# A channel mixer's first matrix product, done as seven half-size products

## Chip, cores and metric

One core of a Trainium2 chip. The metric is the device time of one execution in microseconds (us); lower is better. The kernel runs everything in one launch, from the inputs in HBM to the output in HBM.

## What is computed

Three layers follow each other on two batches of 768 tokens with 512 features: attention within clusters (8 heads of 64), a first mixer with a gate, and a second mixer. The change is in the last part of the second mixer:

```python
def _moe2_ref(x, w_tok1, w_tok2, w_ch1, w_ch2) -> np.ndarray:
    xt = x.transpose(0, 2, 1)
    h = np.maximum(xt @ w_tok1, 0.0) @ w_tok2
    u = x + h.transpose(0, 2, 1)
    h2 = np.maximum(u @ w_ch1, 0.0) @ w_ch2
    return (u + h2).astype(np.float32)
```

`u` is 768x512 for each batch, `w_ch1` 512x1536, `w_ch2` 1536x512. The token mixer is the line with `h`, the channel mixer the line with `h2`.

## The kernel before

Features lie on the 128 partitions and tokens along the free axis, so `xt` holds eight tiles (two batches, four groups of 128 features) of 768 tokens. A block is 384 tokens of one batch; there are four. There is no scheduler: each engine's program is written out by hand in the order of its function, and semaphores (`wait_ge`, `then_inc`) tie them. Work is done in this order: attention in eight pair steps (0 to about 300 us of the span), the first mixer block by block (to about 467 us), then the token mixer, then the channel mixer.

Every float32 product is split in a high and a low part. `passes` (lines 1081 to 1083) issues three matmuls for each 128x128 piece of weights: high weights by high data, high weights by low data, low weights by high data. All three accumulate in one PSUM bank of 384 columns. So every operand needs two tiles before TensorE may use it: a high one (a copy rounded to fp32r) and a low one (the operand less the high one).

Who makes these parts around the change:

- Weights come through `stage`, two slots of 128x1536, by SyncE's queue (line 329). GpSimd's `cut` makes the high part (line 453), and for `w_ch2` the low part as well (line 620). VectorE's `cut_low` makes the low part of the token weights and of `w_ch1` (line 1446). The tiles are `t1h`/`t1l`, `t2h`/`t2l`, `c1h`/`c1l`, `c2h`/`c2l`.
- In the token mixer ScalarE keeps high parts (`x2h`, line 842, and `h1h`, line 849, `keep_h1`), VectorE the low ones (`x2l`, line 1467, and `h1l`, line 1472, `h1_low`) and adds the product to `xt` (line 1479, `add_tokens`). TensorE does `token_up(b)` and `token_down(b)` for batch 0, then for batch 1.
- For the channel mixer ScalarE makes `uh` (line 853) and VectorE `ul` (line 1484, `u_low`). Those of the first block are made between the two halves of the token mixer: in VectorE's program `u_low(0)` stands ahead of `h1_low(1)`, on which TensorE's last part of the token mixer, `token_down(1)`, waits.

The channel mixer is a loop of four blocks on TensorE (`channels`). In each, 12 output tiles of `u @ w_ch1` rotate over the four banks of `ps_s`, each tile four steps of contraction by three passes (144 matmuls). ScalarE makes `h2h` (line 859) and VectorE `h2l` (line 1490) of each. Then four output tiles of the second product use two banks of `ps_v`, each 12 steps by three passes (144 matmuls). VectorE adds `xt` (line 1497) into `result`, and SyncE stores it.

Of the kernel before, what the change touches and what calls it, by code (L numbers as in the profile page):

```python
# [36 lines left out]
C = 16  # L37
# [33 lines left out]
def build(nc, q_t, k_t, v, centroids, mu_k, mu_r, w_k, w_v, w_r, w_tok1, w_tok2, w_ch1, w_ch2, out_t):  # L71
# [76 lines left out]
    early.close()  # L148


    c1h = sb(top, "c1h", [P, PPB, F2], F32R)
    c1l = sb(top, "c1l", [P, PPB, F2], F32R)
    x2_scope = ExitStack()
    x2h = sb(x2_scope, "x2h", [P, KC, DM], F32R)
    x2l = sb(x2_scope, "x2l", [P, KC, DM], F32R)
    x2_scope.close()
    h2l = sb(top, "h2l", [P, NF2, HALF], F32R)
    sb(top, "gap", [P, 2 * KC * DM - NF2 * HALF])
    t1l = sb(top, "t1l", [P, KC, FT], F32R)
    c2h = sb(top, "c2h", [P, NF2, DM], F32R)  # L160
    c2l = sb(top, "c2l", [P, NF2, DM], F32R)
    h1_scope = ExitStack()
    h1h = sb(h1_scope, "h1h", [P, NFT, DM], F32R)
    h1l = sb(h1_scope, "h1l", [P, NFT, DM], F32R)
    h1_scope.close()
    result = sb(top, "result", [P, PPB, HALF])
    sb(top, "gap2", [P, 2 * NFT * DM - PPB * HALF])
    uh = sb(top, "uh", [P, PPB, HALF], F32R)
    ul = sb(top, "ul", [P, PPB, HALF], F32R)
    tok_scope = ExitStack()  # L170
    t1h = sb(tok_scope, "t1h", [P, KC, FT], F32R)
# [43 lines left out]
    h1_ready = sem("h1_ready"); h1h_done = sem("h1h_done"); h1l_done = sem("h1l_done")  # L215
    h_ready = sem("h_ready"); u_done = sem("u_done"); uh_done = sem("uh_done"); ul_done = sem("ul_done")
    c_ready = sem("c_ready"); h2h_done = sem("h2h_done"); h2l_done = sem("h2l_done")
    y_ready = sem("y_ready"); result_done = sem("result_done"); out_done = sem("out_done")


# [7 lines left out]
                       wvh[:, t * n:(t + 1) * n, :], wvl[:, t * n:(t + 1) * n, :]))  # L228
    pieces.append(([(w_tok1.rearrange("(s p) t -> p s t", p=P), 0)], t1h[:, :, :], t1l[:, :, :]))
    pieces.append(([(w_tok2.rearrange("(t p) s -> p t s", p=P), 0)], t2h[:, :, :], t2l[:, :, :]))  # L230
    for t in range(PPB):
        pieces.append(([(w_ch1[t * P:(t + 1) * P, :], 0)], c1h[:, t, :], c1l[:, t, :]))
    for t in range(4):
        n = NF2 // 4
        pieces.append(([(w_ch2[t * n * P:(t + 1) * n * P, :].rearrange("(f p) d -> p f d", p=P), 0)],
                       c2h[:, t * n:(t + 1) * n, :], c2l[:, t * n:(t + 1) * n, :]))
    N_W1, N_WV = PPB, PPB + 4
    N_TOK, N_C1, N_C2 = N_WV + 2, N_WV + 6, N_WV + 10

# [74 lines left out]
    def _(sp):  # L314
# [117 lines left out]
        def store(j):  # L432
            for t in range(PPB):
                sp.wait_ge(result_done, GIVEN + j * PPB + t + 1)
                sp.dma_start(out_t[j, t, :, :], result[:, t, :]).then_inc(out_done, 16)

        with sp.Fori(0, NBLK) as j:
            store(j)
        sp.wait_ge(out_done, 16 * GIVEN + 16 * NBLK * PPB)


# [1 line left out]
    def _(pool):  # L443
# [169 lines left out]
        def cut(n):  # L613

            _, hi, lo = pieces[n]
            pool.wait_ge(stage_in[n % 2], landed(n))
            high(hi, staged(n, hi)).then_inc(w_hi, 1)
            if n < N_W1 or n >= N_C1:
                pool.wait_ge(w_hi, n + 1 if n < N_W1 else n + 1 - (N_WV - N_W1))
# [27 lines left out]
    def _(act):
# [203 lines left out]
        def u_high(j):  # L851
            for t in range(PPB):
                act.activation(uh[:, t, :], tokens(j, t), ACT.Copy).then_inc(uh_done, 1)


        def channels(j, more):
            for f in range(NF2):
                act.wait_ge(c_ready, NF2 * j + f + 1)
                act.activation(h2h[:, f, :], ps_s[:, f % 4, 0:HALF], ACT.Relu).then_inc(h2h_done, 1)  # L859
            if more:  # L860
                act.wait_ge(u_done, 2 * PPB * B)
                u_high(j + 1)
# [12 lines left out]
    @block.tensor
    def _(pe):
# [330 lines left out]
        with pe.Fori(0, NBLK) as j:
            channels(j)


    @block.vector
    def _(dve):
# [268 lines left out]
        def u_low(j):  # L1481
            for t in range(PPB):
                dve.wait_ge(uh_done, PPB * j + t + 1)
                dve.tensor_tensor(ul[:, t, :], tokens(j, t), f32(uh[:, t, :]), ALU.subtract).then_inc(ul_done, 1)


        def channels(j, more):
            for f in range(NF2):
                dve.wait_ge(h2h_done, NF2 * j + f + 1)
                dve.scalar_tensor_tensor(out=h2l[:, f, :], in0=ps_s[:, f % 4, 0:HALF], scalar=0.0, in1=f32(h2h[:, f, :]),  # L1490
                                         op0=ALU.max, op1=ALU.subtract).then_inc(h2l_done, 1)
            if more:
                u_low(j + 1)
            for o in range(PPB):
                dve.wait_ge(y_ready, PPB * j + o + 1)
                dve.wait_ge(out_done, 16 * GIVEN + 16 * PPB * j)
                dve.tensor_tensor(result[:, o, :], tokens(j, o), ps_v[:, o % 2, 0:HALF], ALU.add).then_inc(result_done, 1)  # L1497
# [51 lines left out]
```

## Time and profile before

| what | value |
|---|---|
| three runs, us | 702.11, 701.67, 708.86; median 702.11 |
| the profiled execution | 707.74 us, of which the span from first to last instruction is 706.0 |
| mean granted clock of TensorE in it | 0.981 |
| TensorE matmuls busy | 685.3 us of the span, 3765 instructions |
| VectorE, ScalarE, GpSimd busy | 373.4, 302.4, 213.1 us |
| last us of the token mixer, start of the channel mixer | about 503 us of the span |

The profile is one execution. Its times count from the first instruction; what lies around the span is 1.74 us. A matmul's shown duration is longer than the distance to the next one, since matmuls are pipelined, so the pace of TensorE is read from distances and not from durations.

### The profile page before, as it was taken

To read this page: it belongs to the slowest core of one execution; us is meant where nothing else is said; L and a number is where in the kernel's file an instruction comes from. 1 tells how busy PE (TensorE), PEld (TensorE's weight loads), DVE (VectorE), ACT (ScalarE), POOL (GpSimd) and SP (SyncE) were. 2 spreads that over 40 slices of the span, in tenths; PEclk is the share of its full clock that TensorE was granted. 3 is DMA by queue.
4 is the path that set the end of the run, shared out by engine and by line. 5 is a ranking of instruction groups with operands and counts; after the bars stand their busy time and mean duration, and the time that the engine had idled before them with its cause. 6 is when DMAs were issued, how large, how long until landed. Compare 5 with 4: busy or idle time off the path is not lost.

```text
span 706.0 us, 10916 instructions
## 1 busy us (share of the span) xinstructions
PE 685.3 (97%) x3765; PEld 630.2 (89%) x3765; DVE 373.4 (53%) x661; ACT 302.4 (43%) x637; POOL 213.1 (30%) x177
## 2 busy tenths in 40 slices
PE   9789999999999999999999999999999999999998
PEld 6477888888888887789999999988999999999998
DVE  4746587778778877975762534457321230230210
ACT  2535777676777776873361524211120120120210
POOL 7654766656665749100000000249000000000000
PEclk7879999999999999999999999999999999999999
DMA  7250717162542603030000000252000000000000
GB/s 227 71 154 1 176 27 202 29 173 72 130 107 50 146 12 120 30 123 28 0 0 0 0 0 1 89 181 89 1 1 24 22 0 33 11 0 33 11 11 33
DMA packets 29953, 42.69 MB, mean 60 GB/s; under 512 B 15328, under 2 KB 18144, under 8 KB 29920
## 3 DMA queue, kind: packets, MB, share of 16 engines
q1 hardware_dynamic: 29920, 42.28, 21.1%
q8 instruction: 17, 0.28, 0.2%
q14 instruction: 16, 0.13, 0.1%
HBM read 22.61 MB, written 3.15 MB: 36 GB/s over the span
## 4 chain that ended last, share of the span: by engine, by line
PE 82%; DVE 7%; issue 4%; POOLq 2%; ACT 2%; DMA 2%; POOL 1%; DVEq 0%; SPq 0%; ACTq 0%
PE ps_s L1081 8%; PE ps_s L1082 8%; PE ps_s L1083 8%; PE ps_v L1082 8%; PE ps_v L1081 8%; PE ps_v L1083 8%; PE ps_v L975 8%; PE ps_s L951 4%; PE ps_x L927 4%; PE ps_s L952 4%; PE ps_s L883 2%; DVE halfmax L1294 2%; PE ps_v L968 2%; PE ps_x L1081 2%; PE ps_x L1083 2%
## 5 line engine op out<-in xcount | busy, mean ns | idle before, releaser
L1294 DVE TENSOR_REDUCE halfmax<-ps_x 128x1 f32<-128x384 f32 x186 | 101.4, 553 | 59.9 <-PE ps_x L927 58.3
L582 POOL TENSOR_TENSOR plo<-whole,phi 128x768 fp32r<-128x768 f32 x42 | 76.6, 1824 | 70.0 <-ACT phi L694 69.0
L927 PE MATMUL ps_x<-k,q 128*128 128x384 f32 (+1 forms) x186 | 91.2, 493 | 4.1 <-DVE halfmax L1294 3.1
L859 ACT ACTIVATE h2h<-ps_s 128x384 fp32r<-128x384 f32 x48 | 23.6, 492 | 155.4 <-PE ps_s L1083 155.4
L975 PE MATMUL ps_v<-probs,vones 128*128 128x384 f32 x200 | 82.8, 501 | 0.1
L951 PE MATMUL ps_s<-q,k 128*128 128x384 f32 x192 | 71.3, 372 | 0.0
L1490 DVE SCALAR_TENSOR_TENSOR h2l<-ps_s,h2h 128x384 fp32r<-128x384 f32 x48 | 26.8, 557 | 74.6 <-ACT h2h L859 74.6
L952 PE MATMUL ps_s<-q,k 97*128 97x384 f32 (+1 forms) x192 | 65.8, 343 | 0.0
L1083 PE MATMUL ps_v<-h2h,c2l 128*128 128x384 f32 x192 | 64.2, 334 | 0.0
L1082 PE MATMUL ps_s<-ul,c1h 128*128 128x384 f32 x192 | 64.2, 334 | 0.0
L1082 PE MATMUL ps_v<-h2l,c2h 128*128 128x384 f32 x192 | 64.2, 334 | 0.0
L1081 PE MATMUL ps_s<-uh,c1h 128*128 128x384 f32 x192 | 64.2, 334 | 0.0
L1081 PE MATMUL ps_v<-h2h,c2h 128*128 128x384 f32 x192 | 64.2, 334 | 0.0
L1083 PE MATMUL ps_s<-uh,c1l 128*128 128x384 f32 x192 | 64.2, 334 | 0.0
L693 ACT ACTIVATE whole<-ps_s 128x384 f32<-128x384 f32 x84 | 41.6, 496 | 36.6 <-PE ps_s L952 36.0
L927 PEld LDWEIGHTS ps_x<-k,q 128*128 128x128 f32 (+1 forms) x186 | 36.5, 197 | 20.2 <-DVE halfmax L1294 8.0
L696 ACT ACTIVATE probs<-ps_s 128x384 f32<-128x384 f32 x100 | 44.6, 496 | 21.6 <-PE ps_s L952 20.9
L1497 DVE TENSOR_TENSOR result<-xt,ps_v 128x384 f32<-128x384 f32 x16 | 8.9, 555 | 82.9 <-PE ps_v L1083 82.9
L453 POOL TENSOR_SCALAR t1h<-stage 128x1536 fp32r<-128x1536 f32 x1 | 1.5, 1487 | 160.9 <-PE ps_x L1083 160.9
L1309 DVE RECIPROCAL sums<-sums 128x128 f32<-128x128 f32 x48 | 45.3, 944 | 0.0
L785 ACT ACTIVATE relu<-ps_s 128x384 f32<-128x384 f32 x32 | 15.8, 492 | 67.6 <-PE ps_s L1083 67.3
L975 PEld LDWEIGHTS ps_v<-probs,vones 128*128 128x128 f32 x200 | 36.8, 196 | 7.6 <-ACT sums L707 0.7
(185 smaller groups left out, 1711.3 us busy)
## 6 DMA issues: line engine op xcount, KB each, us to landing
stage<-in_w_ch SPq DMA_DIRECT2D x8, 768.0 KB, 4.5
k<-kh SPq DMA_DIRECT2D x28, 192.0 KB, 3.3
q<-qh SPq DMA_DIRECT2D x28, 192.0 KB, 3.5
qraw<-in_q_t SPq DMA_DIRECT2D x8, 384.0 KB, 4.5
kraw<-in_k_t SPq DMA_DIRECT2D x8, 384.0 KB, 5.1
vones<-in_v SPq DMA_DIRECT2D x16, 192.0 KB, 4.1
out_t<-result SPq DMA_DIRECT2D x16, 192.0 KB, 1.9
k<-kl SPq DMA_DIRECT2D x14, 192.0 KB, 3.9
```

The source lines that it names most:

```text
L582: pool.tensor_tensor(plo[k % 2][:, :], whole[k % 2][:, :], f32(phi[k % 2][:, :]), ALU.subtract).then_inc(plo_done, 1)
L693: act.activation(whole[n // 2 % 2][:, cols], score, ACT.Exp, scale=SCALE)
L696: op = act.activation(whole_probs(n, cut)[:, cols], score, ACT.Exp, scale=SCALE)
L927: pe.matmul(rough_bank(q, n), q1[i][h][r, t * P:(t + 1) * P], k1[i][h][r, half * HALF:(half + 1) * HALF], start=True, stop=True).then_inc( ...
L951: pe.matmul(dst, k2[i][h][:, keys], q2[i][h][:, q], start=True, stop=False)
L952: pe.matmul(dst, k1[i][h][r, keys], q1[i][h][r, q], start=False, stop=True).then_inc(scores_ready, 1)
L975: mm = pe.matmul(dst, vones[i][h][:, c, :], whole_probs(n, cut)[:, cols], start=(c == 0), stop=(c == KC - 1))
L1081: pe.matmul(dst, wh, xh, start=first, stop=False)
L1082: pe.matmul(dst, wh, xl, start=False, stop=False)
L1083: return pe.matmul(dst, wl, xh, start=False, stop=last)
L1294: dve.tensor_reduce(halfmax[:, n // 2, n % 2:n % 2 + 1], rough_bank(q, n), AX.X, ALU.max).then_inc(halfmax_ready, 1)
L1309: dve.reciprocal(sums[i][:, cols], sums[i][:, cols]).then_inc(recip_done, 1)
```

## The change

The product `u @ w_ch1` of a batch is cut in quarters: 256 of the 512 features and 384 of the 768 tokens on the side of `u`, 256 features and 768 outputs on the side of `w_ch1`. Instead of eight products of quarters there are seven, of sums and differences of quarters (Strassen's scheme in Winograd's form). The number of a product within its batch is `i`, and `g` counts them over both batches, 0 to 13. One product is six output tiles (`f`) in six PSUM banks, two steps of contraction, three passes: 36 matmuls.

- TensorE does all 14 products first and then the second product of all four blocks (`channels_out`), now into `ps_x`. Both are written out without a loop.
- The sums that the products go into are held in SBUF in `h2`, 12 tiles of 768 tokens for each batch. ScalarE copies product 0 there (`keep_product`); VectorE adds the others from PSUM (`add_product`): one add of 128x384 for each tile, two in products 2 and 4, 48 for a batch.
- SyncE loads the four quarters of `w_ch1` straight into the places where they are used (`c1s`), three of them when the last gate product is done, the fourth when the first mixer's last product is done. GpSimd makes four sums of quarters and all seven low parts (`c1_sum`, `c1_low`), in place over the quarters; ScalarE makes the seven high parts (`c1_high_part`).
- The data operand of a product is a quarter of `u` or a sum, `usum`. ScalarE makes its high part (`operand_high`), GpSimd its low part and the next sum (`operand_low`, `operand_sum`), except that VectorE makes those of products 0 and 1 and the sum for product 2.
- ScalarE makes the high parts of `w_ch2` (`c2_high_part`) and GpSimd the low ones, now during the products of the second batch.
- ReLU and the split into parts follow from `h2` in SBUF, of the first block during products 12 and 13, of each later block while the last output tile of the block before is computed. The result is added in place in `xt` and stored from there.

The core of the diff:

```diff
+        def product(g):
+
+            b, i = g // PRODUCTS, g % PRODUCTS
+            for f in range(HF2):
...
                 else:
-                    pe.wait_ge(u_done, 2 * PPB * B + f - 3)
-                for t in range(PPB):
-                    if f == 0:
-                        pe.wait_ge(ul_done, PPB * j + t + 1)
-                    w = slice(f * P, (f + 1) * P)
-                    mm = passes(ps_s[:, f % 4, 0:HALF], c1h[:, t, w], c1l[:, t, w], uh[:, t, :], ul[:, t, :],
-                                t == 0, t == PPB - 1)
+                    pe.wait_ge(sum_done, SUMS * past + SUM_OF[before] + f + 1)
+                if f == 0:
+                    pe.wait_ge(ul_done, g + 1)
+                    pe.wait_ge(c1_step, C1_MADE[i])
+                w = slice(f * P, (f + 1) * P)
+                for k in range(2):
+                    mm = passes(product_bank(f), c1w[i][0][:, k, w], c1w[i][1][:, k, w],
+                                uh[:, g % 2, k, :], ul[:, g % 2, k, :], k == 0, k == 1)
                 mm.then_inc(c_ready, 1)
...
+        c1_sum(1, a11, a21, MINUS)
+        pool.wait_ge(c1_in[2], 16)
+        pool.wait_ge(c1_step, 1)
+        c1_sum(2, a22, s3, MINUS)
+        pool.wait_ge(c1_step, 2)
+        c1_low(1, 2)
+        c1_low(0, 2)
         pool.wait_ge(v_ready, NBLK * PPB)
...
+        for g in range(2, PRODUCTS * B):
+            operand_low(pool, g)
+            if 1 <= (g + 1) % PRODUCTS <= 4:
+                operand_sum(pool, g + 1)
+            if 0 <= g - PRODUCTS - 2 < 4:
+                c2_low(N_C1 + g - PRODUCTS - 2)
...
+        c1_high_part(6)
+        operand_high(0)
+        operand_high(1)
         keep_h1(1)
...
         add_tokens(0)
-        u_low(0)
+        dve.wait_ge(u_done, 2 * PPB)
+        operand_low(dve, 0)
+        operand_sum(dve, 1)
+        operand_low(dve, 1)
+        operand_sum(dve, 2)
         h1_low(1)
         add_tokens(1)
```

New functions that it calls (an operand is 128x768 elements, `uh` and `ul` have two slots):

```diff
+    def operand_low(engine, g):
+        engine.wait_ge(uh_done, g + 1)
+        engine.tensor_tensor(ul[:, g % 2, :, :], operand(g // PRODUCTS, g % PRODUCTS), f32(uh[:, g % 2, :, :]),
+                             MINUS).then_inc(ul_done, 1)
+
+    def operand_sum(engine, g):
...
+        engine.wait_ge(ul_done, g)
+        engine.tensor_tensor(usum[:, :, :], first, second, op).then_inc(usum_done, 1)
...
+        def operand_high(g):
+            b, i = g // PRODUCTS, g % PRODUCTS
+            if g >= 2:
+                act.wait_ge(c_ready, HF2 * (g - 1))
+            if i in WHOLE_OPERANDS:
+                act.wait_ge(u_done, 2 * PPB * (b + 1))
+            else:
+                act.wait_ge(usum_done, 4 * b + i)
+            act.activation(uh[:, g % 2, :, :], operand(b, i), ACT.Copy).then_inc(uh_done, 1)
```

GpSimd's program before, from the token weights to its end (`t1h`, `t2h` are the token weights' high parts, `c1h` that of `w_ch1`, `c2h` and `c2l` the parts of `w_ch2`):

```order
L453 TENSOR_SCALAR t1h<-stage 128x1536
L453 TENSOR_SCALAR t2h<-stage 128x1536
L453 TENSOR_SCALAR c1h<-stage 128x1536 x4
L453 TENSOR_SCALAR c2h<-stage 128x1536
L620 TENSOR_TENSOR c2l<-stage,c2h 128x1536
```

The last two rows come four times in turn. GpSimd's program now, from the same place to the first operands (`c1s` are quarters of `w_ch1` and their sums, `c1w` the parts that TensorE reads, `h` high and `l` low, `usum` a sum of quarters of `u`):

```order
L508 TENSOR_SCALAR t2h<-stage 128x1536
L697 TENSOR_TENSOR c1s1l<-c1s0l,c1s2h 128x1536
L697 TENSOR_TENSOR c1s2l<-c1s3l,c1s1l 128x1536
L701 TENSOR_TENSOR c1w1l<-c1s1l,c1w1h 128x1536
L701 TENSOR_TENSOR c1w0l<-c1s0l,c1w0h 128x1536
L697 TENSOR_TENSOR c1s4l<-c1s2h,c1s3l 128x1536
L701 TENSOR_TENSOR c1w3l<-c1s3l,c1w3h 128x1536
L697 TENSOR_TENSOR c1s6l<-c1s5l,c1s2l 128x1536
L701 TENSOR_TENSOR c1w2l<-c1s2l,c1w2h 128x1536
L701 TENSOR_TENSOR c1w4l<-c1s4l,c1w4h 128x1536
L701 TENSOR_TENSOR c1w5l<-c1s5l,c1w5h 128x1536
L701 TENSOR_TENSOR c1w6l<-c1s6l,c1w6h 128x1536
```

Eleven TENSOR_TENSOR of 128x1536 stand where four TENSOR_SCALAR and four pairs stood. VectorE's program between the two halves of the token mixer, before (`xt` is the token update of batch 0, `h1l` the low part on which TensorE's last token product waits):

```order
L1467 TENSOR_TENSOR x2l<-ps_s,x2h 128x512 x4
L1479 TENSOR_TENSOR xt<-xt,ps_s 128x384 x8
L1484 TENSOR_TENSOR ul<-xt,uh 128x384 x4
L1472 SCALAR_TENSOR_TENSOR h1l<-ps_x,h1h 128x512 x2
L1479 TENSOR_TENSOR xt<-xt,ps_s 128x384 x8
```

And VectorE's program there now:

```order
L1619 TENSOR_TENSOR x2l<-ps_s,x2h 128x512 x4
L1631 TENSOR_TENSOR xt<-xt,ps_s 128x384 x8
L313 TENSOR_TENSOR ul<-xt,uh 128x768
L324 TENSOR_TENSOR usum<-xt 128x768
L313 TENSOR_TENSOR ul<-usum,uh 128x768
L324 TENSOR_TENSOR usum<-usum,xt 128x768
L1624 SCALAR_TENSOR_TENSOR h1l<-ps_x,h1h 128x512 x2
```

Four instructions on 128x384 have become four on 128x768, ahead of the same `h1l`. ScalarE's program at the same place now has seven high parts of weights and two operands around its token work (before, only the four `uh` stood between the last `x2h` and `h1h`):

```order
L936 ACTIVATE x2h<-ps_s 128x512 x4
L961 ACTIVATE c1w2h<-c1s2l 128x1536
L961 ACTIVATE c1w4h<-c1s4l 128x1536
L961 ACTIVATE c1w5h<-c1s5l 128x1536
L961 ACTIVATE c1w6h<-c1s6l 128x1536
L953 ACTIVATE uh<-xt 128x768
L953 ACTIVATE uh<-usum 128x768
L943 ACTIVATE h1h<-ps_x 128x512 x2
```

The other three high parts stand ahead of the first `h1h`.

## Rows read from the trace of the kernel before

**Rows 1.** The page: busy time, share and instructions of each engine; then the chain by engine.

```profile
PE 685.3 (97%) x3765; PEld 630.2 (89%) x3765; DVE 373.4 (53%) x661; ACT 302.4 (43%) x637; POOL 213.1 (30%) x177
...
PE 82%; DVE 7%; issue 4%; POOLq 2%; ACT 2%; DMA 2%; POOL 1%; DVEq 0%; SPq 0%; ACTq 0%
```

**Rows 2.** Stretch, each engine in turn: start:end length, busy (x instructions), clock, DMA share, GB/s.

```profile
503.30:553.40 50.10, 50.10 (x291) 50.10 (x290) 10.92 (x21) 7.55 (x16) 0.00 (x0) 1.00 0.04 13
```

**Rows 3.** Costliest groups: the first product's third pass; the second product's, channel mixer.

```profile
L1083 PE MATMUL ps_v<-h2h,c2l 128*128 128x384 f32 x192 | 64.2, 334 | 0.0
L1083 PE MATMUL ps_s<-uh,c1l 128*128 128x384 f32 x192 | 64.2, 334 | 0.0
```

**Rows 4.** Timeline, VectorE in the last block: start, length, instruction, idle before.

```profile
690.48 0.56 DVE L1497 TENSOR_TENSOR result<-xt,ps_v 128x384 f32<-128x384 f32 x1 [5.69 <-PE ps_v L1083]
...
702.97 0.56 DVE L1497 TENSOR_TENSOR result<-xt,ps_v 128x384 f32<-128x384 f32 x1 [5.69 <-PE ps_v L1083]
```

**Rows 5.** Timeline, GpSimd, from the last gate product to its end.

```profile
445.72 1.49 POOL L453 TENSOR_SCALAR t1h<-stage 128x1536 fp32r<-128x1536 f32 x1 [160.86 <-PE ps_x L1083]
...
456.59 1.48 POOL L453 TENSOR_SCALAR c1h<-stage 128x1536 fp32r<-128x1536 f32 x1 [7.95 <-DMA stage<-in_w_ch]
459.82 1.48 POOL L453 TENSOR_SCALAR c1h<-stage 128x1536 fp32r<-128x1536 f32 x1 [1.75 <-DMA stage<-in_w_ch]
...
484.00 3.54 POOL L620 TENSOR_TENSOR c2l<-stage,c2h 128x1536 fp32r<-128x1536 f32 x1
487.48 1.80 POOL L453 TENSOR_SCALAR c2h<-stage 128x1536 fp32r<-128x1536 f32 x1
489.37 3.69 POOL L620 TENSOR_TENSOR c2l<-stage,c2h 128x1536 fp32r<-128x1536 f32 x1
```

**Rows 6.** Timeline, VectorE, around the two halves of the token mixer.

```profile
451.99 1.76 DVE L1446 TENSOR_TENSOR t2l<-stage,t2h 128x1536 fp32r<-128x1536 f32 x1
...
467.55 0.55 DVE L1440 TENSOR_TENSOR xt<-gate,ps_v 128x384 f32<-128x384 f32 x1
...
484.14 2.11 DVE L1479 TENSOR_TENSOR xt<-xt,ps_s 128x384 f32<-128x384 f32 x4 [2.04 <-PE ps_s L1083]
486.84 7.10 DVE L1484 TENSOR_TENSOR ul<-xt,uh 128x384 fp32r<-128x384 f32 x4 [0.59 <-ACT uh L853]
493.86 1.36 DVE L1472 SCALAR_TENSOR_TENSOR h1l<-ps_x,h1h 128x512 fp32r<-128x512 f32 x2
```

**Rows 7.** Tile ul in 480:500: shortest, median and longest in ns; first and last start.

```profile
L1484 DVE TENSOR_TENSOR ul<-xt,uh x4: 546/1464/3855, 486.8 to 493.4; 128x384 fp32r<-128x384 f32 x4
```

**Rows 8.** Timeline, ScalarE at the same place; then TensorE from its last token_up(1) matmul.

```profile
486.29 1.77 ACT L853 ACTIVATE uh<-xt 128x384 fp32r<-128x384 f32 x4 [9.10 <-DVE xt L1479]
489.82 0.60 ACT L849 ACTIVATE h1h<-ps_x 128x512 fp32r<-128x512 f32 x1 [1.76 <-PE ps_x L1083]
...
493.47 0.39 PE L1083 MATMUL ps_x<-x2h,t1l 128*128 128x512 f32 x1
494.69 0.41 PE L1081 MATMUL ps_s<-t2h,h1h 128*128 128x384 f32 x1 [0.82 <-DVE h1l L1472]
```

**Rows 9.** Groups by form, whole span: what a copy or subtraction of each size takes.

```profile
L582 POOL TENSOR_TENSOR plo<-whole,phi 128x768 fp32r<-128x768 f32 x42 | 76.6, 1824 | 70.0 <-ACT phi L694 69.0 <-issue 1.0
L769 ACT ACTIVATE kh<-kraw 128x768 fp32r<-128x768 f32 x1 | 0.8, 844 | 0.0
L803 ACT ACTIVATE wvh<-stage 128x1024 fp32r<-128x1024 f32 x4 | 4.2, 1058 | 0.2 <-DMA stage<-in_w_v 0.2
```

**Rows 10.** Stretches with TensorE's pauses at the start: length, busy PE (x), clock last but two.

```profile
10.26:23.91 13.65, 12.28 (x53) 8.47 (x52) 7.85 (x17) 3.45 (x5) 8.60 (x11) 0.50 0.42 134
...
51.22:54.63 3.41, 0.79 (x7) 0.46 (x6) 3.34 (x5) 0.00 (x0) 2.63 (x2) 1.00 0.00 0
54.63:58.04 3.41, 3.41 (x10) 2.81 (x10) 1.06 (x3) 1.94 (x4) 0.00 (x0) 0.50 0.02 5
58.04:100.00 41.96, 41.43 (x233) 35.13 (x232) 27.74 (x55) 29.67 (x66) 26.00 (x23) 1.00 0.34 85
```

More of the change, by code:

```diff
@@ L54 @@
 X_GIVEN = 2
+HF2 = NF2 // 2
+PRODUCTS = 7
+MINUS, PLUS = ALU.subtract, ALU.add
 HEAD_GIVEN = 4
@@ L148, in build, with slots @@
     early.close()
-    c1h = sb(top, "c1h", [P, PPB, F2], F32R)
-    c1l = sb(top, "c1l", [P, PPB, F2], F32R)
+    def slots(first, last):
+        made, like = ExitStack(), ExitStack()
+        parts = [[sb(made, f"c1w{i}{n}", [P, 2, F2 // 2], F32R) for n in "hl"] for i in range(first, last)]
+        made.close()
+        whole = [[sb(like, f"c1s{i}{n}", [P, 2, F2 // 2]) for n in "hl"] for i in range(first, last)]
+        like.close()
+        return parts, whole
+    c1w, c1s = slots(0, 4)
+    c2w = [[sb(top, f"c2w{i}{n}", [P, NF2 // 4, DM], F32R) for n in "hl"] for i in range(4)]
     x2_scope = ExitStack()
@@ L155, in build @@
     x2l = sb(x2_scope, "x2l", [P, KC, DM], F32R)
+    t1l = sb(x2_scope, "t1l", [P, KC, FT], F32R)
     x2_scope.close()
[L157 to L169, printed above, removed]
+    second_h2 = sb(top, "second_h2", [P, NF2, S])
+    for all_of, more in zip((c1w, c1s), slots(4, PRODUCTS)):
+        all_of.extend(more)
+    h2w = [[sb(top, f"h2w{i}{n}", [P, 4, HALF], F32R) for n in "hl"] for i in range(3)]
+    uh = sb(top, "uh", [P, 2, 2, HALF], F32R)
+    ul = sb(top, "ul", [P, 2, 2, HALF], F32R)
     tok_scope = ExitStack()
+    h1h = sb(tok_scope, "h1h", [P, NFT, DM], F32R)
+    h1l = sb(tok_scope, "h1l", [P, NFT, DM], F32R)
+    sb(tok_scope, "gap", [P, 1536])
     t1h = sb(tok_scope, "t1h", [P, KC, FT], F32R)
@@ L865, in _ @@
+        keep_turned(0)
+        act.wait_ge(z_ready, NBLK * PPB)
+        act.wait_ge(c1_in[0], 16)
+        c1_high_part(0)
+        act.wait_ge(c1_step, 1)
+        c1_high_part(1)
+        act.wait_ge(c1_in[2], 16)
+        c1_high_part(3)
         keep_h1(0)
         keep_turned(1)
-        act.wait_ge(u_done, 2 * PPB)
-        u_high(0)
-        keep_h1(1)
-        with act.Fori(0, NBLK - 1) as j:
-            channels(j, True)
-        channels(NBLK - 1, False)
+        act.wait_ge(c1_step, 5)
@@ new lines, in _ @@
+        c1_high_part(2)
+        c1_high_part(4)
+        act.wait_ge(c1_in[3], 16)
+        c1_high_part(5)
+        act.wait_ge(c1_step, 7)
+        c1_high_part(6)
+        operand_high(0)
+        operand_high(1)
+        keep_h1(1)
+        for b in range(B):
+            keep_product(b)
+            for i in range(2, PRODUCTS + 2 if b < B - 1 else PRODUCTS):
+                operand_high(PRODUCTS * b + i)
+                if b > 0 and i < 6:
+                    c2_high_part(N_C1 + i - 2)
@@ L875, in _ @@
+        act.wait_ge(sum_done, SUMS)
+        for f in range(NF2):
+            if f % 4 == 0:
+                act.wait_ge(c_ready, HF2 * (PRODUCTS + 4 + f // 4 + 1))
+            relu_high(0, f)
+        for j in range(1, NBLK):
+            act.wait_ge(sum_done, SUMS * (j // 2 + 1))
+            for f in range(NF2):
+                relu_high(j, f)
     @block.tensor
@@ L1201, in channels @@
                     w = slice(o * P, (o + 1) * P)
-                    mm = passes(ps_v[:, o % 2, 0:HALF], c2h[:, f, w], c2l[:, f, w], h2h[:, f, :], h2l[:, f, :],
-                                f == 0, f == NF2 - 1)
+                    mm = passes(ps_x[:, o % 2, 0:HALF], c2w[f // 3][0][:, f % 3, w], c2w[f // 3][1][:, f % 3, w],
+                                h2w[f // 4][0][:, f % 4, :], h2w[f // 4][1][:, f % 4, :], f == 0, f == NF2 - 1)
+                    if o == PPB - 1 and f < NF2 - 1:
+                        mm.then_inc(h2_used, 1)
                 mm.then_inc(y_ready, 1)
-        pe.wait_ge(w_lo_dve, N_C1 - N_W1)
-        with pe.Fori(0, NBLK) as j:
-            channels(j)
+        for g in range(PRODUCTS * B):
+            product(g)
+        pe.wait_ge(w_lo_pool, N_W1 + N_C2 - N_C1)
+        for j in range(NBLK):
+            channels_out(j)
     @block.vector
@@ L1479, in add_tokens, with add_product, add @@
                 dve.tensor_tensor(u, u, ps_s[:, n % 4, 0:HALF], ALU.add).then_inc(u_done, 1)
[L1481 to L1497, printed above, removed]
+        def add_product(b, i, f):
+            at = SUMS * b
+            if i == 1:
+                dve.wait_ge(kept_done, HF2 * b + f + 1)
+            else:
+                dve.wait_ge(sum_done, at + SUM_OF[i])
+            dve.wait_ge(c_ready, HF2 * (PRODUCTS * b + i) + f + 1)
+            m = product_bank(f)
+            def add(to, a, x, op):
+                dve.tensor_tensor(to, a, x, op).then_inc(sum_done, 1)
+            x11, x12, x21, x22 = (corner(b, r, n, f) for r in range(2) for n in range(2))
+            if i == 1:
+                add(x22, x11, m, PLUS)
+            elif i == 2:
+                add(x12, x11, m, PLUS)
+                add(x22, x22, m, PLUS)
+            elif i == 3:
+                add(x21, x22, m, MINUS)
+            elif i == 4:
+                add(x12, x12, m, PLUS)
+                add(x22, x22, m, PLUS)
+            elif i == 5:
+                add(x11, x11, m, PLUS)
+            elif i == 6:
+                add(x12, x12, m, PLUS)
@@ L1508, in _ @@
         add_tokens(0)
-        u_low(0)
+        dve.wait_ge(u_done, 2 * PPB)
[3 more added lines that the diff above has]
+        operand_sum(dve, 2)
         h1_low(1)
         add_tokens(1)
-        with dve.Fori(0, NBLK - 1) as j:
-            channels(j, True)
-        channels(NBLK - 1, False)
+        for g in range(PRODUCTS * B):
+            b, i = g // PRODUCTS, g % PRODUCTS
+            for f in range(HF2):
+                if i >= 1:
+                    add_product(b, i, f)
+                if g == PRODUCTS * B - 2 and f >= 2:
+                    relu_low(0, f - 2)
+                if g == PRODUCTS * B - 1 and f >= 2:
+                    relu_low(0, f + 2)
+        for f in range(8, NF2):
+            relu_low(0, f)
+        for j in range(NBLK):
+            for o in range(PPB - 1):
+                add_result(j, o)
+            if j < NBLK - 1:
+                for f in range(NF2):
+                    relu_low(j + 1, f)
+            add_result(j, PPB - 1)
     top.close()
```

149 lines of the change are left out of this document (106 added, 43 removed).

## The prediction, made before the changed kernel ran

> **What bounds the kernel.** I read the page first: TensorE's matmuls are busy 97% of the span and hold 82% of the chain that ended last; VectorE has 7%, GpSimd itself 1% [rows 1]. Then the stretches, to see whether this also holds where the change acts. It does: in a block of the channel mixer TensorE is busy the whole 50.1 us at full clock, VectorE 10.9, ScalarE 7.6, GpSimd not at all [rows 2]. So a matmul less is worth its full pace there, and the other engines have room to pay for it. What they are given must not stop TensorE, and the place to look for that is the seam before the channel mixer, where TensorE waits for VectorE already now: it pauses from 493.86 to 494.69 for `h1l` [rows 8].
>
> **What goes.** The first product has 3 x 192 = 576 matmuls, as has the second [rows 3]. After the change it has 14 x 36 = 504, so 72 go. Their price is not the 334 ns of a row (they overlap) but the pace: two output tiles, 72 matmuls, lie between 690.48 and 702.97, that is 12.49 us, 0.1735 us each [rows 4]. The 72 that go are just as many: **-12.5 us**. The new matmuls have the same shape and order of passes, so the same pace. One product is 36 x 0.1735 = 6.25 us; the sums below go by that.
>
> **Sizes of the new instructions.** GpSimd takes 3.5 us for a subtraction of 128x1536 (`c2l` [rows 5]) and 1.82 for 128x768 [rows 9]. ScalarE takes 0.84 for a copy of 768 and 1.06 for 1024 [rows 9], so by that slope about 1.5 for 1536. VectorE takes 1.76 for two SBUF inputs of 1536 [rows 6] and 0.55 for 384 [rows 7], so 0.95 for 768. An add from PSUM with one SBUF input takes 0.53 in a row of four, also with GpSimd at work beside it (484.14, within `c2l` of 484.00) [rows 5, 6].
>
> **The seam, GpSimd's side.** The three quarters are asked for when the last gate product is done, at 445.7. The trace has the first 768 KB 4.5 us after the ask at 452.1 (GpSimd's start at 456.59) and the next 3.2 us behind it [rows 5], so two are in by 453.4 and the third by 456.6. VectorE's `t2l`, two SBUF inputs, ends at 453.75 [rows 6]. From there GpSimd has eleven steps of 3.5 us in a row: the first four end at 467.7, just when the first mixer's last product is done (VectorE takes it up at 467.55 [rows 6]), so that wait costs nothing; the seven others end at about 471.2, 474.7, 478.2, 482, 485.5, 489 and 492.5. The high parts on ScalarE fit in its idle time (9.1 us before `uh` alone [rows 8]). Product 0 needs the fourth step and product 2 the eighth (482), long before the products begin near 507. So the weights themselves are late for nobody. The removed `c1l` steps on VectorE were covered and give nothing.
>
> **The seam, VectorE's side.** But GpSimd is now in this chain when VectorE gets its four steps of 128x768, each with two SBUF inputs, and ahead of `h1_low(1)`. Before, the four `ul` of 384 took 7.10 us where 4 x 0.55 = 2.2 would do. The order of ends tells how: the shortest 0.55, the longest 3.86 [rows 7]; it began at 489.6 and ended at 493.5, just after GpSimd's `c2l` of 489.37 had ended at 493.06; and GpSimd's `c2h` took 1.80 in place of 1.48 [rows 5, 6]. One such VectorE step waits for the GpSimd instruction that is running, then GpSimd's next one waits for it: they take turns. I work the new seam by that:
>
> - `uh(0)` is ready at 486.3 + 0.84 = 487.1. GpSimd is in its tenth step until 489. `ul(0)` runs 489 to 490.
> - GpSimd's last step runs 490 to 493.5; `usum(1)` waits for it and ends at 494.5.
> - ScalarE copies it (495.3), `ul(1)` ends at 496.3, `usum(2)` at 497.3; GpSimd is done and holds nobody now.
> - ScalarE's `keep_h1(1)` stands behind `uh(1)`: ready at about 496.5. `h1l` follows `usum(2)`: 498.0. TensorE can go on at about 498.2.
>
> Before, it went on at 494.69: **+3.5 us**. Bounds: with GpSimd's chain 2 us earlier only one step of it is met, and TensorE goes on at 496.1 (+1.4); with the chain 4 us later three steps stand in the way and it is 501 (+6.5). Queued behind VectorE's steps are `h1l` and the second `add_tokens`, and TensorE waits for the first of these alone.
>
> The Trainium skill, page "SBUF — State Buffer", section "Who interferes with whom", says that a VectorE instruction with two SBUF inputs and a GpSimd instruction that reads SBUF hold a shared port in turn, each for its whole length. By that rule the seam costs the 3.5 us above. Had the row meant that VectorE is merely slower in proportion (7.10 against 2.2 us, a factor of 3.2), the first two steps would take 3.1 us each, the others 0.95, and the seam would be +2.3.
>
> **The clock.** The pause grows from 0.8 to 4.4 us. At the start of the span a pause of 2.6 us (PE busy 0.79 us in 51.22:54.63) was followed by a granted clock of 0.50, the 1.2 GHz level, for 3.41 us, and with TensorE busy all the time it was back at 1.00 [rows 10]. Half pace for 3.41 us costs 1.7 us. Here TensorE is dense on both sides of the pause, so I take this one: **+1.7 us**. Bounds: 0, if the clock stays, and 6.8, half of the 13.65 us at 0.50 that the span also shows (10.26:23.91) [rows 10], where the matmuls were short and sparse.
>
> **The products.** Product g may start when its low part is there. `operand_high(g)` starts when product g-2 ends: 0.84, then GpSimd 1.82: ready after 2.7 of 6.25 us; the next sum takes it to 4.5. In the second batch ScalarE's keep (6 x 0.49) and GpSimd's `c2` low parts (3.5) come in: for products 9 and 10 GpSimd has 1.8 + 1.8 + 3.5 = 7.1 us in 6.25. It starts product 9's 1.4 us into its window and falls behind by 0.9 a product, and has the low part for product 11 about 5.3 us into a window of 6.25: ready 0.9 us early, the tightest place. Cost 0, if a step went wrong there 1 or 2 us. VectorE's adds are 6 x 0.53 = 3.2 a product, 6.4 in products 2 and 4; six banks give it five tiles (5.2 us) of room: 0. The parts of `w_ch2` are ready before product 13.
>
> **The second product.** ReLU parts of block 0: the last third may only start when product 13 is over, but is first read at 24 x 0.1735 = 4.2 us after that and needs 1.1 us: 0. For a later block, ScalarE and VectorE follow through the last output tile; VectorE's 12 steps of about 0.6 us take 7.2 us against 6.25, so they end some 2 us into the next block, whose last tile of h2 is read at 5.7: 0. The end is as before: an add of 0.56 and a store. I add **+0.4** for a dozen hand-overs between instructions that I cannot price one by one; bounds 0 and 2.
>
> **Sum.** -12.5 + 3.5 + 1.7 + 0.4 = -6.9 us. The profiled execution took 707.74 us (span 706.0 and 1.74 around it), so it would take 700.8. The median of the three runs is 5.6 us lower, at 702.11; nothing in the change depends on that difference, so the forecast is 702.1 - 6.9 = **695.2 us**. With the bounds: -12.5 + 1.4 = -11.1 at best (691.0; 690 with the pause as it was), and -12.5 + 6.5 + 6.8 + 2 = +2.8 at worst (704.9), which needs all ends at once.
>
> **Rivals.**
> 1. The seam costs nearly nothing: GpSimd's chain is early enough, or the clock stays. -12.5 + 1.4 to 2.5 = -11.1 to -10: 691.5. For it: each step of GpSimd is a plain 3.5 us and nobody waits before. Against: eleven of them from 453.75 simply last until 492.
> 2. The seam is longer, or GpSimd's tight window in the second batch stops TensorE: -12.5 + 6.5 + 1.7 + 1.5 = -2.8, 699.3. For it: the landing of 3 x 768 KB at once is taken from rows with one or two under way. Against: 0.9 us of room even at the tightest.
> 3. Slower: VectorE's adds from PSUM are held by GpSimd's steps as well. Then products 2 and 4 have 6.4 of adds and 3.65 of GpSimd in turn, 10.0 in 6.25 us, +3.8 each, four of them, +15: -12.5 + 15 + 5.6 = +8.1, 710. It decides from 6.25 us of VectorE and GpSimd together in a product. Against: four adds in 2.11 us beside `c2l` [rows 5, 6].
> 4. The change does not do what it says: TensorE's pace is bound by something else there, such as its loads of weights or the fetch of a program that is now written out straight, so that 72 matmuls less give nothing: about +2 at most and -3 at least, say 701. Against: all the busy time is dense, and the straight code ahead of 503 ran at the same pace.
>
> **Chances.** Forecast 0.50, within its own range of 693.5 to 697.5; rival 1 0.20; rival 2 0.17; rival 3 0.05; rival 4 0.08. A measurement of this kernel can tell about 1%, 7 us, from no change. The forecast lies just on that edge, so half of its chance counts as faster: 0.25 + 0.20 = 0.45; slower 0.05 and a little of rivals 2 and 4, together 0.07; within 1% 0.48. The range is 690.0 to 702.5: it leaves out rival 3, and the far ends of 2 and 4.
>
> **What would show it.** Right: TensorE's distance between two results is still 6.25 us, and 504 matmuls read `c1w`; `ul(0)` to `usum(2)` last from about 487 to 497, with each of the first two ending just behind a GpSimd step; TensorE pauses about 4.4 us before `token_down(1)`, and a stretch at 0.50 follows; between products no idle time of TensorE is put down to `ul` or to a sum. Wrong: TensorE idle before products 9 to 12 (rival 2), adds of more than 0.6 us while GpSimd works (rival 3), a pause under 2 us at the seam (rival 1), or a pace above 0.18 us a matmul (rival 4).

## The result: 1.0% faster, and the profile after

| what | before | after |
|---|---|---|
| median of 20 runs each, us | 702.64 | 696.41 |
| lowest and highest | 700.18, 708.86 | 692.39, 702.42 |
| ratio of the times, 95% interval | | 0.9896 (0.9878 to 0.9913) |
| span of the profiled execution | 706.0 | 692.7 |
| from the end of the last `token_up(1)` matmul to the end of the span | 212.1 | 204.8 |

The medians are 6.2 us apart, and the ratio stands for 7.3 us of 702.6. The two profiled spans are 13.3 us apart, but 6.0 of these lie ahead of the seam, where TensorE still does the same matmuls in both: the last `token_up(1)` matmul ends at 493.86 before (493.47 + 0.39, [rows 8]) and at 487.86 after (487.47 + 0.39, below). Over the first 60 us TensorE had a mean clock of 0.77 in the execution before and of 0.91 in the one after. So profiles are compared from that matmul on: 706.0 - 493.86 = 212.1 and 692.7 - 487.86 = 204.8, **-7.3 us**. I call this stretch the tail.

The page of the changed kernel: busy time, and the chain that ended last by engine. TensorE has 72 matmuls less than in [rows 1], the others have more work, and the chain is nearly as it was.

```profile
PE 668.1 (96%) x3693; PEld 613.9 (89%) x3693; DVE 410.7 (59%) x741; ACT 328.5 (47%) x658; POOL 272.6 (39%) x198
...
PE 80%; DVE 8%; issue 4%; POOLq 4%; ACT 2%; POOL 1%; DMA 1%; DVEq 0%; ACTq 0%; SPq 0%
```

Stretches of the changed kernel, columns as in [rows 2]: the pause at the seam, the matmuls at the low clock after it, the 14 products.

```profile
487.86:491.75 3.89, 0.00 (x0) 0.03 (x1) 2.95 (x5) 1.82 (x3) 0.00 (x0) 0.76 0.00 0
491.75:496.71 4.96, 4.96 (x16) 4.96 (x17) 0.45 (x1) 0.00 (x0) 0.00 (x0) 0.50 0.00 0
503.20:590.60 87.40, 87.40 (x506) 87.40 (x505) 54.31 (x104) 25.57 (x38) 45.61 (x22) 1.00 0.06 19
```

In the third row TensorE is never idle: 504 matmuls last from 502.43 to 589.79, 87.4 us, 0.1733 us each, the pace of before [rows 4]. The last results are 6.24 us apart, as before:

```profile
683.59 0.55 DVE L1670 TENSOR_TENSOR xt<-xt,ps_x 128x384 f32<-128x384 f32 x1 [5.68 <-PE ps_x L1219]
689.83 0.56 DVE L1670 TENSOR_TENSOR xt<-xt,ps_x 128x384 f32<-128x384 f32 x1 [5.69 <-PE ps_x L1219]
```

So the saving is there whole, and what was lost was lost at the seam. Timeline of VectorE there, after (compare [rows 6]):

```profile
478.14 2.12 DVE L1631 TENSOR_TENSOR xt<-xt,ps_s 128x384 f32<-128x384 f32 x4 [2.05 <-PE ps_s L1219]
481.24 2.74 DVE L313 TENSOR_TENSOR ul<-xt,uh 128x768 fp32r<-128x768 f32 x1 [0.99 <-ACT uh L953]
484.01 4.13 DVE L324 TENSOR_TENSOR usum<-xt 128x768 f32<-128x768 f32 x1
489.05 0.96 DVE L313 TENSOR_TENSOR ul<-usum,uh 128x768 fp32r<-128x768 f32 x1 [0.91 <-ACT uh L953]
490.05 0.96 DVE L324 TENSOR_TENSOR usum<-usum,xt 128x768 f32<-128x768 f32 x1
490.92 1.28 DVE L1624 SCALAR_TENSOR_TENSOR h1l<-ps_x,h1h 128x512 fp32r<-128x512 f32 x2
```

GpSimd (compare [rows 5]): the first, the eighth and the last two of its eleven steps. VectorE's `t2l`, ahead of them, ends at 447.75.

```profile
446.37 4.74 POOL L697 TENSOR_TENSOR c1s1l<-c1s0l,c1s2h 128x1536 f32<-128x1536 f32 x1 [3.72 <-DMA c1s2h<-in_w_ch]
...
472.69 3.52 POOL L701 TENSOR_TENSOR c1w2l<-c1s2l,c1w2h 128x1536 fp32r<-128x1536 f32 x1 [0.41 <-ACT c1w2h L961]
...
479.64 3.52 POOL L701 TENSOR_TENSOR c1w5l<-c1s5l,c1w5h 128x1536 fp32r<-128x1536 f32 x1
483.11 4.22 POOL L701 TENSOR_TENSOR c1w6l<-c1s6l,c1w6h 128x1536 fp32r<-128x1536 f32 x1
```

And TensorE, which goes on when `h1l` is there (compare [rows 8]):

```profile
487.47 0.39 PE L1219 MATMUL ps_x<-x2h,t1l 128*128 128x512 f32 x1
491.75 0.66 PE L1217 MATMUL ps_s<-t2h,h1h 128*128 128x384 f32 x1 [3.89 <-DVE h1l L1624]
```

Read VectorE's and GpSimd's rows together. `ul(0)` is started at 481.24, lasts 2.74 where the same instruction later takes 0.96, and ends at 483.98, 0.82 us after GpSimd's `c1w5l` (483.16). GpSimd's next step then takes 4.22 in place of 3.5 and ends at 487.33; `usum(1)` waits for it and ends 0.81 after that, at 488.14. The two later steps find GpSimd at rest. It was the same with the first of the eleven: it takes 4.74 us and ends at 451.11, 3.4 behind the end of `t2l`.

### The profile page after: what moved, and what is told of

The parts are those of the page before. It is cut to its first block, busy times and chain, and to the rows that moved or that the text cites. A ratio compares the mean times of both kernels' runs of the same rounds, so it can differ in the third digit from the quotient of the medians.

```text
span 692.7 us, 10699 instructions
## 1 busy us (share of the span) xinstructions
PE 668.1 (96%) x3693; PEld 613.9 (89%) x3693; DVE 410.7 (59%) x741; ACT 328.5 (47%) x658; POOL 272.6 (39%) x198
## 4 chain that ended last, share of the span: by engine, by line
PE 80%; DVE 8%; issue 4%; POOLq 4%; ACT 2%; POOL 1%; DMA 1%; DVEq 0%; ACTq 0%; SPq 0%
PE ps_v L1111 7%; PE ps_x L1217 7%; PE ps_x L1219 7%; PE ps_x L1218 7%; PE ps_s L1217 6%; PE ps_s L1219 6%; PE ps_s L1218 6%; PE ps_v L1219 5%; PE ps_v L1218 5%; PE ps_v L1217 5%; PE ps_s L1087 4%; PE ps_x L1063 4%; PE ps_s L1088 4%; DVE halfmax L1446 2%; PE ps_v L1104 2%
## 5 line engine op out<-in xcount | busy, mean ns | idle before, releaser
L1111 PE MATMUL ps_v<-probs,vones 128*128 128x384 f32 x200 | 80.9, 491 | 0.1
L1670 DVE TENSOR_TENSOR xt<-xt,ps_x 128x384 f32<-128x384 f32 x16 | 8.9, 553 | 68.4 <-PE ps_x L1219 68.4
L1217 PE MATMUL ps_s<-mixh,w1h 128*128 128x384 f32 x128 | 43.0, 336 | 0.0
L1217 PE MATMUL ps_v<-sqh,wvh 128*128 128x384 f32 x128 | 42.8, 335 | 0.0
L1219 PE MATMUL ps_v<-sqh,wvl 128*128 128x384 f32 x128 | 42.8, 334 | 0.0
L1218 PE MATMUL ps_s<-mixl,w1h 128*128 128x384 f32 x128 | 42.8, 334 | 0.0
L1219 PE MATMUL ps_s<-mixh,w1l 128*128 128x384 f32 x128 | 42.8, 334 | 0.0
L1218 PE MATMUL ps_v<-sql,wvh 128*128 128x384 f32 x128 | 42.8, 334 | 0.0
L1087 PEld LDWEIGHTS ps_s<-q,k 128*128 128x128 f32 x192 | 36.4, 189 | 6.7 <-ACT phi L788 0.8
L788 ACT ACTIVATE phi<-ps_s 128x384 fp32r<-128x384 f32 x84 | 42.0, 499 | 0.0
```

Of the source, the lines that this page charges most:

```text
L788: op = act.activation(phi[n // 2 % 2][:, cols], score, ACT.Exp, scale=SCALE)
L1087: pe.matmul(dst, k2[i][h][:, keys], q2[i][h][:, q], start=True, stop=False)
L1111: mm = pe.matmul(dst, vones[i][h][:, c, :], whole_probs(n, cut)[:, cols], start=(c == 0), stop=(c == KC - 1))
L1217: pe.matmul(dst, wh, xh, start=first, stop=False)
L1218: pe.matmul(dst, wh, xl, start=False, stop=False)
L1219: return pe.matmul(dst, wl, xh, start=False, stop=last)
```

## The experiments

All are edits of the changed kernel except the sixth. "Tail" is the stretch defined above, of the profiled execution. Each kernel ran six or twelve times; the medians are below, those of the kernel before in the same jobs 703.55 (the first four) and 702.09 (the last three).

### 1. `h1l` ahead of the steps for product 1

```diff
         operand_low(dve, 0)
         operand_sum(dve, 1)
+        h1_low(1)
         operand_low(dve, 1)
         operand_sum(dve, 2)
-        h1_low(1)
...
         operand_high(0)
-        operand_high(1)
         keep_h1(1)
+        operand_high(1)
```

> One edit: h1_low(1) and keep_h1(1) go ahead of the steps for product 1 (ul(1), usum(2), uh(1)); ul(0) and usum(1) stay in front. Theory (VectorE's steps in front of h1l take turns with GpSimd and hold TensorE): h1l(0) ends at about 488.8 of the changed kernel's span instead of 491.6, so TensorE's pause at the seam is 0.9 instead of 3.9 us, the clock stays at 1.00 there, and the time from the last token_up(1) matmul to the end falls from 204.8 by 3.0 + 2.5 = 5.5 to 199.3 us; the whole by 5.5 of 696.4. Rival (the pause comes from elsewhere, as the late ps_x tile or the weights of w_ch1): pause and time stay.

Median 691.17 us (689.77 to 692.81), ratio to before 0.9828 (0.9791 to 0.9866); 5.2 us under the changed kernel. Its tail is 689.13 - 489.41 = 199.7, where 199.3 was expected. (The ends of spans are given here to one more digit than a page shows.) TensorE in it: the last `token_up(1)` matmul and the next one.

```profile
489.02 0.39 PE L1219 MATMUL ps_x<-x2h,t1l 128*128 128x512 f32 x1
490.49 0.41 PE L1217 MATMUL ps_s<-t2h,h1h 128*128 128x384 f32 x1 [1.08 <-DVE h1l L1624]
```

The pause is 1.08 us and the clock stays at 1.00. `ul(0)` and `usum(1)` still take 2.77 and 4.15 us, but only these two now stand in front of `h1l`. So VectorE's steps ahead of `h1l` made the pause.

### 2. GpSimd's last two weight steps later

```diff
+        pool.wait_ge(usum_done, 2)
         c1_low(5, 6)
         c1_low(6, 7)
```

> One edit: GpSimd's last two steps (low parts of weights 5 and 6) wait until VectorE has made usum(2); VectorE's and ScalarE's order stays. Theory of turns: with GpSimd still, ul(0) and usum(1) take 0.96 us each instead of 2.74 and 4.13, usum(2) ends at about 486, h1l(0) is there before token_up(1) ends, the pause is under 0.5 us, the clock stays: about -6 us against the changed kernel. GpSimd's two steps then run 486 to 493 and cost nothing. Rival (VectorE's order alone makes the pause, four steps of 0.96 and a copy on ScalarE are too long in any case): the pause stays above 2 us.

Median 690.29 us (690.01 to 691.97), ratio 0.9814 (0.9779 to 0.9850): 6.1 us under the changed one. Of the kernels that make all passes it has the lowest median, but six runs each do not tell it from experiment 1; the tails are 1.3 us apart. Its tail is 690.17 - 491.75 = 198.4, and TensorE does not pause at all at the seam. VectorE's same four steps, in the same order, and then GpSimd's first deferred one:

```profile
485.13 0.96 DVE L313 TENSOR_TENSOR ul<-xt,uh 128x768 fp32r<-128x768 f32 x1 [0.99 <-ACT uh L954]
486.12 0.96 DVE L324 TENSOR_TENSOR usum<-xt 128x768 f32<-128x768 f32 x1
487.99 0.96 DVE L313 TENSOR_TENSOR ul<-usum,uh 128x768 fp32r<-128x768 f32 x1 [0.91 <-ACT uh L954]
488.98 0.96 DVE L324 TENSOR_TENSOR usum<-usum,xt 128x768 f32<-128x768 f32 x1
489.86 0.68 DVE L1625 SCALAR_TENSOR_TENSOR h1l<-ps_x,h1h 128x512 fp32r<-128x512 f32 x1
```

```profile
490.02 3.50 POOL L701 TENSOR_TENSOR c1w5l<-c1s5l,c1w5h 128x1536 fp32r<-128x1536 f32 x1 [6.42 <-DVE usum L324]
```

Nothing but GpSimd's work beside them was taken away, and 2.74 and 4.13 us became 0.96 each. So the four steps are not too long in themselves; GpSimd's work beside them made the pause. This run alone does not tell turns from a VectorE that is slower in proportion, since both would give 0.96 here. The ends of the steps tell it: in the changed kernel and in experiments 1, 3 and 4, `ul(0)` and `usum(1)` each end 0.81 or 0.82 us behind the end of a GpSimd step.

### 3. The pause filled with matmuls

```diff
         token_up(1)
+        for _ in range(20):
+            pe.matmul(ps_v[:, 0, 0:HALF], t2h[:, 0, 0:P], t2h[:, 0, 0:HALF], start=True, stop=True)
         token_down(1)
```

> One edit: 20 extra matmuls of 128x384 between token_up(1) and token_down(1), written to a bank that nobody reads; they only fill the pause (3.5 of its 3.9 us). Theory (the pause costs twice: its length and the half clock after it, 4.96 us of matmuls at 0.50): the granted clock stays at 1.00 and the time falls by 2.5 us against the changed kernel although TensorE does more. Rival (the low clock after the pause costs nothing, since something else sets the pace there): 0, or +0.2.

Median 693.11 us (690.82 to 694.67), ratio 0.9852 (0.9813 to 0.9890). The tail is 691.70 - 489.14 = 202.6, 2.2 us less than without the 20 matmuls. TensorE and a stretch around the seam:

```profile
488.97 3.66 PE L1316 MATMUL ps_v<-t2h 128*128 128x384 f32 x20
493.06 0.41 PE L1217 MATMUL ps_s<-t2h,h1h 128*128 128x384 f32 x1 [0.43 <-DVE h1l L1626]
```

```profile
488.00:500.00 12.00, 11.57 (x66) 11.09 (x65) 6.68 (x9) 1.82 (x3) 0.63 (x1) 1.00 0.01 1
```

The useful matmuls go on 3.92 us after the last `token_up(1)` one, as in the changed kernel (3.89), but the clock is 1.00 throughout. So the low clock alone cost 2.2 us, where 2.5 was expected; the rest of the loss is the pause.

### 4. 72 matmuls less once more

```diff
                 for k in range(2):
+                    if i in (0, 5, 6):
+                        pe.matmul(product_bank(f), c1w[i][0][:, k, w], uh[:, g % 2, k, :], start=k == 0, stop=False)
+                        mm = pe.matmul(product_bank(f), c1w[i][0][:, k, w], ul[:, g % 2, k, :], start=False, stop=k == 1)
+                        continue
                     mm = passes(product_bank(f), c1w[i][0][:, k, w], c1w[i][1][:, k, w],
```

> Leaves out the third pass (low weights by high data) in products 0, 5 and 6 of each batch: 72 matmuls less, the number that the change took away. Theory (TensorE alone sets the pace among the products, 0.1735 us a matmul): -12.5 us against the changed kernel, no new idle time of TensorE. Rival (operands or adds are nearly as late as TensorE, so that further matmuls saved give less): -6 or less, and TensorE idle in front of products 1 to 3 of a batch.

This kernel leaves out one of the three passes in six of the 14 products; it computes less than the others and serves only to measure. Median 684.06 us (680.03 to 687.02), 12.35 us under the changed kernel, ratio 0.9722 (0.9679 to 0.9764). The tail is 681.04 - 488.40 = 192.6, 12.2 less. TensorE waits at the seam as before (3.91 us) and nowhere among the products. So each matmul among the products is worth its full pace, also where a product is a third shorter.

### 5. GpSimd's low part made twice in products 9 to 12

```diff
...
         for g in range(2, PRODUCTS * B):
+            if 9 <= g <= 12:
+                pool.wait_ge(uh_done, g + 1)
+                pool.tensor_tensor(ul[:, g % 2, :, :], operand(g // PRODUCTS, g % PRODUCTS), f32(uh[:, g % 2, :, :]), MINUS).then_inc(twice, 1)
+                pool.wait_ge(twice, g - 8)
             operand_low(pool, g)
```

> GpSimd makes the low part of the operand twice in products 9 to 12 (four more steps of 1.85 us). Theory (GpSimd has about 1 us to spare at product 11 and is the next limit in the second batch): worked out from the changed kernel's timeline, product 10 starts 1.9 us late, product 11 another 2.9, product 12 another 0.7: TensorE waits 5.5 us in sum where 7.4 us of steps are added, and the time rises by 5.5 us, up to 7.7 if the clock falls after the longest pause. Rival (GpSimd's steps are hidden as a whole, since it is busy 39% of the span): 0.

Median 701.20 us (698.90 to 704.38): 4.8 us above the changed kernel, and all of its gain over the kernel before is gone within the interval (ratio 0.9974, 0.9948 to 1.0001). The tail is 698.10 - 488.48 = 209.6, +4.8. But the seam was cheaper in this execution: from the last `token_up(1)` matmul to product 0 it took 502.34 - 488.48 = 13.9 us, and 502.43 - 487.86 = 14.6 in the changed kernel. From product 0 to the end it is 698.10 - 502.34 = 195.8 against 692.7 - 502.43 = 190.3: **+5.5**, as expected. TensorE at product 10, GpSimd before it, and the stretches of the pause and of the low clock:

```profile
564.57 0.34 PE L1223 MATMUL ps_v<-uh,c1w2l 128*128 128x384 f32 x1
566.73 0.41 PE L1221 MATMUL ps_s<-uh,c1w3h 128*128 128x384 f32 x1 [1.82 <-DVE second_h L1648]
```

```profile
562.90 1.85 POOL L735 TENSOR_TENSOR ul<-usum,uh 128x768 fp32r<-128x768 f32 x1
564.83 1.80 POOL L313 TENSOR_TENSOR ul<-usum,uh 128x768 fp32r<-128x768 f32 x1
```

```profile
564.91:566.73 1.82, 0.00 (x0) 0.03 (x1) 1.10 (x3) 0.00 (x0) 1.74 (x2) 1.00 0.95 368
566.73:567.59 0.86, 0.86 (x5) 0.86 (x6) 0.00 (x0) 0.00 (x0) 0.86 (x1) 1.00 0.15 55
567.59:571.00 3.41, 3.41 (x13) 3.41 (x12) 1.11 (x2) 2.22 (x2) 3.41 (x2) 0.50 0.02 5
```

The profile puts this wait down to VectorE's `second_h`; but product 10 starts at 566.73, 0.1 us after GpSimd's second `ul` (564.83 + 1.80 = 566.63), and that is the wait that came last. The pauses are 1.82, 0.97 and 0.39 us, 3.2 in sum where 5.5 was expected, yet product 12 starts just when it was to, 5.4 us later after product 0 than in the changed kernel: the clock fell for 3.41 us after the first pause, product 10 took longer, and so product 11 had less to wait for. Here the price of the clock is hidden in the wait for GpSimd. The rival, that GpSimd's steps are hidden because it is busy 39% of the span, is ruled out.

### 6. The kernel before with the seam's order mended

```diff
+        h1_low(1)
         u_low(0)
-        h1_low(1)
...
+        keep_h1(1)
         u_high(0)
-        keep_h1(1)
```

> The kernel before with keep_h1(1) and h1_low(1) ahead of uh and ul of the first block: the seam's order mended without the change. Theory: its seam costs only the pause of 0.8 us, so -0.8 us at most against the kernel before, and from the last token_up(1) matmul to the end 211.3 us. The rival would be that much of what the mended seam gave the changed kernel (5 to 6 us) is there to be had without it: -3 us or more.

Median 703.05 us, ratio to the kernel before 1.0008 (0.9979 to 1.0037): no difference that can be measured. The tail is 705.00 - 493.96 = 211.0, 1.1 less, and the pause is gone. What the mended order gives the changed kernel is therefore not to be had without the change: the seam became dear by the change.

### 7. Both mends at once

The edits of experiments 1 and 2 together.

> Both mends at once in the changed kernel: h1_low(1) ahead of the steps for product 1, and GpSimd's last two weight steps after usum(2). The pause is already gone with the second alone, so theory says the same as there, within 0.5 us: 198.4 us from the last token_up(1) matmul to the end. If something else at the seam was still hidden, it is less by 1 us or more.

Median 691.16 us (688.79 to 693.75), ratio 0.9820 (0.9777 to 0.9862), tail 690.12 - 491.66 = 198.5. The same as with the second alone; nothing else is hidden there.

## Why the prediction came out: point by point

- **The forecast** was 695.2 us, -6.9; measured are 696.41 and -6.2 by the medians, -7.3 by the tail. The ratio's interval (0.9878 to 0.9913) has the chosen 1% in it, so between "faster by over 1%" and "within 1%" the runs do not decide clearly.
- **What goes, -12.5.** Held: 504 matmuls in 87.4 us, no idle time among them, and a second lot of 72 gave -12.2 (experiment 4). Where neither kernel pauses at the seam (experiments 6 and 2), the tails are 211.0 and 198.4, 12.6 apart. Rival 4, a pace that something else sets, is ruled out.
- **The seam, +3.5.** Measured 3.89 - 0.82 = +3.1. The turns are there step by step, and experiment 2 shows GpSimd to be their cause. The size was 0.4 too large, and it lies in the first two steps: GpSimd's running step ended 1.9 us after VectorE was ready, as forecast, but `usum(1)` ended 6.9 us after that moment (488.14 - 481.24), not 7.4, since each VectorE step ended 0.8 and not 0.96 us behind GpSimd's. The rival reading of the row, a VectorE slower in proportion, gave +2.3 and falls: a step alone takes 0.96, one that meets GpSimd ends behind GpSimd's. The 1.9 itself was met in part by luck: ten steps of 3.5 from the end of `t2l` at 453.75 end at 488.75, which the prediction rounded up to 489, and the measured chain ended 0.4 us later than such a sum, because `c1w2l` waited 0.41 us for ScalarE's `c1w2h`, a wait that the prediction had at nothing.
- **The clock, +1.7.** This is the term that was too small: experiment 3 gives 2.2. The stretch at 0.50 was not 3.41 us but 6.83: the pause's mean clock of 0.76 over 3.89 us is 2.02 us at 1.00 and 1.87 at 0.50, and 4.96 us with matmuls follow. From the first of these matmuls to the 16th it took 4.94 us (491.75 to 496.69); 15 steps at the full pace take 2.6, so this reading gives 2.3. In experiment 5 the stretch behind the same pause was 3.41 us, and the seam cost 0.7 us less: some 1.6, close to the forecast's 1.7. So the length was mis-sized, not the price of 3.41 us.
- **Hand-overs, +0.4.** Measured about -0.1: -12.5 + 3.1 + 2.2 = -7.2 leaves -0.1 of -7.3. None was needed; the new chains cost nothing where TensorE has work. So the terms missed by 0.4 too much (seam), 0.5 too little (clock) and 0.5 too much (hand-overs); that the sum lies within 0.4 of the tail's -7.3 is in part because these misses cancel.
- **The products.** No wait at all, as worked out. The tightest place was given as product 11, with its low part 0.9 us early. Measured: that step ends at 568.27 + 1.86 = 570.13, and product 11 starts at 571.07, 0.9 us later. Experiment 5 shows that this small room is real: 7.4 us of steps more cost 5.5 from product 0 on.
- **Rival 3**, VectorE's adds from PSUM held by GpSimd, is ruled out: the adds take 545 to 556 ns. Here are 32 of each batch; in the second, GpSimd is at work almost without a break from 553.85 to 580.38:

```profile
L1644 DVE TENSOR_TENSOR first_h<-first_h,ps_s x32: 545/553/555, 510.0 to 544.3; 128x384 f32<-128x384 f32 x32
L1644 DVE TENSOR_TENSOR second_h<-second_h,ps_s x32: 545/554/556, 553.7 to 588.0; 128x384 f32<-128x384 f32 x32
```

- **Rivals 1 and 2**: the seam was neither free nor longer than the forecast. What rival 1 describes is what experiments 1 and 2 make: its 691.5 stands beside 691.2 and 690.3.

The section "Who interferes with whom" of the page "SBUF — State Buffer" in the Trainium skill says that a VectorE instruction with two SBUF inputs contends with a GpSimd instruction that reads SBUF. The trace agrees: 2.74 and 4.13 us in place of 0.96. The same section says that a VectorE instruction with at most one SBUF input, outside the modes that use both of its port pairs, does not contend. The adds above, at 545 to 556 ns, bear this out. Experiment 5 has the first case once more: a step of `h2w0l` with two SBUF inputs, begun at 586.60 while GpSimd's last `ul` ran until 587.68, took 1.50 us where the median is 0.55.

## What to carry to other kernels

When TensorE is the bound and the other engines keep up, a matmul saved is worth its full pace, and the loss has to be looked for where its stream is cut: list who stands ahead of the next thing TensorE waits for on each in-order engine. Work moved to GpSimd can also have a price on VectorE. Here VectorE's steps with two inputs from SBUF paid it, and its adds from PSUM did not. One wait that keeps the two apart (experiment 2) and a shorter chain ahead of `h1l` (experiment 1) gave nearly the same. A pause of TensorE can cost more than its own length: here 3.9 us of pause brought 2.2 us of slow matmuls after it, while after the pause of 1.08 us in experiment 1 the clock stayed at 1.00.

## What the runs showed of the hardware that was not expected

- The clock fell after pauses shorter than I had reckoned with. At the gate of the first mixer's first block, code that no kernel here changed, TensorE paused 1.77 to 2.03 us in five of nine profiles, and in four of these the clock was at 0.50 for 3.41 us after it; in the fifth (1.82 us, experiment 3) it stayed, as it did in the four profiles with 1.43 to 1.58 us. The pause of 1.82 us at product 10 in experiment 5 was followed by a low clock too. In the changed kernel:

```profile
307.00:308.82 1.82, 0.00 (x1) 0.00 (x1) 1.52 (x3) 1.81 (x3) 0.00 (x0) 1.00 1.09 357
308.98:312.39 3.41, 3.41 (x12) 3.41 (x12) 1.18 (x2) 1.09 (x3) 0.00 (x0) 0.50 0.68 220
```

- One pause of about 3.9 us was followed by a low clock of 6.83 us in two profiles (changed kernel, experiment 4), of 3.41 in another (experiment 5), with the same matmuls behind it. In the first two the clock fell within the pause, in the third only when the matmuls had begun again. Why it differs stays open.
- Matmuls of 128x384 at the low clock were not twice as slow: behind the seam's pause one started every 0.32 us (492.21, 492.53, 492.85 in the changed kernel), against 0.1735 at the full clock.
